# One plain pair instead of two ahead of the seven-product pairs of a channel mixer, with the first input sums made earlier

### What is the reference?

```python
h = np.maximum(xt @ w_tok1, 0.0) @ w_tok2        # token products
u = x + h.transpose(0, 2, 1)
h2 = np.maximum(u @ w_ch1, 0.0) @ w_ch2          # w_ch1 512x1536, w_ch2 1536x512
return (u + h2).astype(np.float32)
```

### What was edited?

The number of plain pairs goes from two to one, so pair 1 becomes a pair of seven products. The parked sums loaded are one pair lower at each place of the list: those of pair 1 take the place of those of pair 2, and so on; the places among the weights stay, and the last pairs follow at the end. For the first chunk, each of the four input sums on VectorE moves behind one of the last four token products, and their low and high parts behind the last of these, ahead of the first `h` unit; before, they stood behind the first and second `h` units. A dense unit that is alone in its window of eight steps has its quarters in steps 1, 3, 5, 6 instead of 1, 3, 5, 7 (windows 2 and 3 have such a unit).

```diff
-N_PLAIN = 2
+N_PLAIN = 1
...
+ALONE = (1, 3, 5, 6)
+
 def quanta_by(step):
 
     done = sum(4 * len(WINDOWS[at]) for at in WINDOWS if at < step // 8)
-    return done + 4 * len(WINDOWS.get(step // 8, ())) * (step % 8 + 1) // 8
+    own = 4 * len(WINDOWS.get(step // 8, ()))
+    return done + (sum(step % 8 >= at for at in ALONE) if own == 4 else own * (step % 8 + 1) // 8)
...
         channel_up_pieces(2, PH_P)
         for p in range(3, NP):
             channel_down_pieces(2 * p, 2 * p + 2)
-            sum_pieces(p + 1)
-        for g in range(NP + 1, N_PAIRS):
+            sum_pieces(p)
+        for g in range(NP, N_PAIRS):
             sum_pieces(g)
...
-                if u == ("h", 0, 1):
+                if u == ("p", 1, 1, KT - 1):
                     input_sums_high(0, range(4))
...
-            def input_sums(c):
+            def input_sum(c, i):
                 u = out_sb[c % 2]
                 b11, b12, b21, b22 = u[:, 0:2, 0:HC], u[:, 0:2, HC:CHUNK], u[:, 2:4, 0:HC], u[:, 2:4, HC:CHUNK]
                 dve.wait_ge(up_again, KT * (c + 1))
-                dve.tensor_tensor(t_raw(c, 0), b12, b11, ALU.subtract).then_inc(t_summed, 1)
-                dve.wait_ge(t_summed, 4 * c + 1)
-                dve.tensor_tensor(t_raw(c, 1), b22, t_raw(c, 0), ALU.subtract).then_inc(t_summed, 1)
-                dve.wait_ge(t_summed, 4 * c + 2)
-                dve.tensor_tensor(t_raw(c, 2), b21, t_raw(c, 1), ALU.subtract).then_inc(t_summed, 1)
-                dve.tensor_tensor(t_raw(c, 3), b22, b12, ALU.subtract).then_inc(t_summed, 1)
+                if i in (1, 2):
+                    dve.wait_ge(t_summed, 4 * c + i)
+                if i == 0:
+                    ins = dve.tensor_tensor(t_raw(c, 0), b12, b11, ALU.subtract)
+                if i == 1:
+                    ins = dve.tensor_tensor(t_raw(c, 1), b22, t_raw(c, 0), ALU.subtract)
+                if i == 2:
+                    ins = dve.tensor_tensor(t_raw(c, 2), b21, t_raw(c, 1), ALU.subtract)
+                if i == 3:
+                    ins = dve.tensor_tensor(t_raw(c, 3), b22, b12, ALU.subtract)
+                ins.then_inc(t_summed, 1)
...
-                if u == ("h", 0, 0):
-                    input_sums(0)
-                if u == ("h", 0, 1):
+                if u[:3] == ("p", 1, 1):
+                    input_sum(0, u[3])
+                if u == ("p", 1, 1, KT - 1):
                     input_sums_low(0, range(4))
...
                 if p == 4 and c + 1 < N_CHUNK:
-                    input_sums(c + 1)
+                    for i in range(4):
+                        input_sum(c + 1, i)
```

### What did one profiled run look like?

The page is one execution under the profiler, slowest core; times in us unless marked ns, Lnnn a source line. Parts: engine busy times, 40 slices in busy tenths (PEclk is TensorE's granted clock), DMA queues, the critical chain, the costliest instruction groups (busy, mean ns, idle before and its releaser), DMA issues.

```text
span 488.1 us, 8877 instructions
## 1 busy us (share of the span) xinstructions
PE 476.9 (98%) x3310; PEld 424.9 (87%) x3310; DVE 275.4 (56%) x650; ACT 208.5 (43%) x443; POOL 227.8 (47%) x244
## 2 busy tenths in 40 slices
PE   5999999999999999999999999999999999999997
PEld 4777889889888899998888998898898998999895
DVE  6778875886675327653221366556843559443324
ACT  5898876776673431113331343123422224242210
POOL 4554552643262679305886549975313222242200
PEclk9999999999999999999999999999999999999999
DMA  5764323432301333102675224343132111221002
GB/s 184 264 196 152 109 89 119 123 126 83 109 3 50 97 123 110 50 0 60 214 240 172 66 69 126 112 131 105 43 130 85 46 44 43 104 72 64 1 0 86
DMA packets 28364, 48.81 MB, mean 100 GB/s; under 512 B 3104, under 2 KB 9248, under 8 KB 28320
## 3 DMA queue, kind: packets, MB, share of 16 engines
q1 hardware_dynamic: 28176, 48.23, 31.0%
q10 hardware_dynamic: 144, 0.00, 0.0%
HBM read 41.93 MB, written 6.29 MB: 99 GB/s over the span
## 4 chain that ended last, share of the span: by engine, by line
PE 94%; DVE 3%; ACT 1%; issue 1%; DMA 1%; DVEq 0%; ACTq 0%
PE bank L1218 26%; PE bank L1219 25%; PE bank L1220 25%; PE bank L1300 5%; PE bank L1257 4%; PE bank L1233 3%; PE bank L1234 2%; PE bank L1292 1%; PE bank L1273 1%; PE bank L1506 1%; DVE masked L969 1%; DMA par_i<-params 1%; DVE q_st L953 0%; PE bank L1265 0%; DVE q_st L958 0%
## 5 line engine op out<-in xcount | busy, mean ns | idle before, releaser
L647 POOL TENSOR_TENSOR sw_lo<-stage,sw_hi 128x512 fp32r<-128x512 f32 x32 | 44.0, 1398 | 108.4 <-ACT sw_hi L735 108.4
L772 ACT ACTIVATE probs<-masked,small 128x288 f32<-128x288 f32 (+1 forms) x96 | 49.0, 512 | 32.2 <-DVE small L969 30.2
L609 POOL TENSOR_TENSOR k_lo<-k_raw,k_hi 128x512 fp32r<-128x512 f32 x23 | 29.7, 1292 | 60.2 <-ACT k_hi L701 60.2
L1218 PE MATMUL bank<-hch_hi,wc_hi 128*128 128x512 f32 x144 | 56.4, 392 | 0.0
L1219 PE MATMUL bank<-hch_lo,wc_hi 128*128 128x512 f32 x144 | 56.4, 392 | 0.0
L1220 PE MATMUL bank<-hch_hi,wc_lo 128*128 128x512 f32 x144 | 56.0, 389 | 0.0
L969 DVE CUSTOM_DVE_ANT_0 masked<-bank,masks 128x288 f32<-128x288 f32 (+1 forms) x96 | 40.7, 426 | 22.5 <-PE bank L1234 20.0
L1233 PE MATMUL bank<-k_hi,q_st 128*128 128x288 f32 (+1 forms) x96 | 34.7, 363 | 4.3 <-DVE q_st L953 3.6
L1143 DVE TENSOR_TENSOR st<-bank,st 128x512 f32<-128x512 f32 x16 | 11.1, 692 | 49.4 <-PE bank L1220 49.4
L751 ACT ACTIVATE hch_hi<-bank 128x256 fp32r<-128x256 f32 x16 | 6.1, 384 | 64.6 <-PE bank L1220 64.6
L628 POOL TENSOR_TENSOR wc_lo<-stage,wc_hi 128x512 fp32r<-128x512 f32 x24 | 32.2, 1343 | 2.0
(11 more groups left out here) (176 smaller groups left out, 1404.0 us busy)
## 6 DMA issues: line engine op xcount, KB each, us to landing
stage<-w_c SPq DMA_DIRECT2D x36, 256.0 KB, 2.9
stage<-parked SPq DMA_DIRECT2D x32, 256.0 KB, 2.6
k_raw<-kT SPq DMA_DIRECT2D x23, 256.0 KB, 2.8
q_raw<-qT SPq DMA_DIRECT2D x23, 256.0 KB, 3.2
v_sl<-vL SPq DMA_DIRECT2D x12, 264.0 KB, 3.1
parked<-sw_raw SPq DMA_DIRECT2D x6, 512.0 KB, 4.0
outT<-out_sb SPq DMA_DIRECT2D x11, 256.0 KB, 2.2
stage<-w_sp SPq DMA_DIRECT2D x12, 192.0 KB, 2.5
```

What stands on the lines that cost most here:

```text
L609: pool.tensor_tensor(k_lo[:, hs, c0:c0 + P], raw, k_hi[:, hs, c0:c0 + P], ALU.subtract).then_inc(k_ready, 1)
L647: pool.tensor_tensor(lo, staged(n), hi, ALU.subtract).then_inc(w_lo_ready, 1)
L772: act.activation(probs[:, n % N_PROB, 0:w], masked[:, n % N_MASKED, 0:w], ACT.Exp, bias=least[:, n % 8:n % 8 + 1], scale=-1.0).then_inc(ex ...
L1218: pe.matmul(out, a_hi, b_hi, start=first, stop=False, skip_group_check=skip)
```

### How long did it take before?

| | before |
|---|---|
| median of 3 runs | 489.25 us (489.13 to 489.81) |
| profiled execution | 489.97 us, span 488.1 us |
| TensorE busy (matmul) | 476.9 us, 98% |
| VectorE, ScalarE, GpSimd busy | 56%, 43%, 47% |
| granted TensorE clock, mean | 0.999 of full speed |
| chain that ended last | TensorE 94%, VectorE 3%, ScalarE 1%, issue 1%, DMA 1% |

### What did the forecast say?

TensorE was taken as never idle, so its work and any new wait count. Pair 2's second part moving from 316.05 to near 323.3 us, 7.2 us net including 0.45 us gained, gave 496.5 us, range 493.5 to 499.0 us.

### Did it help?

New time over old: 1.0148, so slower.

| | before | changed |
|---|---|---|
| median | 489.53 us (4 runs, 489.13 to 490.19) | 496.94 us (4 runs, 496.50 to 497.06) |
| span of the profiled execution | 488.1 us | 495.1 us |
| granted TensorE clock, mean | 0.999 | 0.993 |

The changed kernel takes 1.0148 times the time of before (95% interval 1.0136 to 1.0160). It is slower by 7.4 us.

A forecast was written before the change was run, and what follows sets the result against it.

The forecast's parts named there:

- The mechanism: ScalarE, reaching pair 3's sums near 310 us, sits until 321.1 us with the copy for pair 2 behind it.
- The size of the net loss, 7.2 us: Second part of pair 2 starts near 323.3 us instead of 316.05 us; 7.2 us net, containing the 0.45 us gained.
- The gain from moving two quarters of dense units one step earlier in the attention stage: Attention stage: moving two quarters by one step was taken as 0.1 us or less.
- The wait for the low input sums ahead of pair 1: TensorE ahead of pair 1: a wait of 1 to 2 us for the low input sums, contained in the net loss.
- The gain meant by the exchange: TensorE: one plain pair of 5.5 us becomes a pair of seven products of 5.0 us, about 0.45 us less.
- GpSimd without a break: GpSimd's staging queue: works without a break from 293 us on, so the place of the sums can't come sooner.

### Why was the prediction right, and why part of it by offsetting errors?

**The mechanism was right.** The prediction said that ScalarE would stand at the high part of pair 3's weight sums, with its copy for pair 2 behind it, because those sums now had a place in the staging list that GpSimd could not serve earlier, and that TensorE would stand in turn. That is the main cause of the slowdown. In the changed kernel ScalarE waited 8.50 and 1.42 us for the two halves, and TensorE 6.06 us for what hangs on the copy. With pair 3's sums staged four weight pieces earlier, and the later sums at their places of before, the kernel took 489.11 us in place of 496.94 us, where the kernel before took 489.99 us in the same series. With those sums staged late as in the changed kernel, but the copy alone moved ahead of their high part, it took 492.21 us. Taking away a plain pair brought ScalarE to the sums in that place at 308.5 us instead of 320.1 us, while the place itself, behind the same weight pieces, came only 1.7 to 2.1 us earlier.

**The size of the net loss, 7.2 us, was right by offset.** It was the difference of two starts of the second part of pair 2, 316.05 us before and 323.3 us foreseen. It started at 321.10 us, 2.2 us sooner, and then ran 1.8 us longer than the prediction had it. Three terms were off:

- The gain from moving two quarters of dense units one step earlier in the attention stage was put at 0.1 us or less. The two waits that the move takes away, 0.52 and 0.59 us ahead of the transposes at 33 and 45 us, stood in the trace of before and were not read. In the changed kernel the token products and all behind them stand 1.75 us earlier, of which 0.87 us are already there at the ninth score product. With this move alone, and two plain pairs as before, the kernel took 488.08 us against 489.99 us. That everything stood earlier is most of the 2.2 us: GpSimd's last piece ahead of the sums began 1.66 us sooner, and the second half of the sums was taken 2.10 us sooner, at 319.03 us. How much of the 0.87 us is the move's stays open.
- The granted clock was left out. TensorE idled from about 315.0 us; the clock was 1.00 to 318 us, 0.58 in the next microsecond and 0.50, the level of 1.2 GHz, from 319 us to nearly 325 us. The second part of pair 2 took 3.96 us instead of 2.16 us. With the wait filled by unneeded matmuls it took 2.26 us, with the clock at 1.00, and the kernel 495.00 us, 1.9 us less. The Trainium skill, "TensorE: Matmul & The Clock Gate", Part 1: The HAM clock gate, says that "the default state is throttled, and activity releases the throttle"; the trace agrees, with the fall in the idle stretch and the return to 1.00 at 325 us, after 4 us of matmuls.
- The wait for the low input sums ahead of pair 1 was put at 1 to 2 us and was 0.72 us. It moved nothing behind the long wait, since the second part of pair 2 hung on GpSimd's queue and not on when TensorE came there.

**The sum as measured**, by starts of TensorE in the two traces: 1.75 us earlier up to the plain pair; 0.59 us later from there to the first part of pair 2 (16.95 us against 16.36 us); 6.22 us more in the block ahead of the second part (8.96 us against 2.74 us); 1.80 us of slow clock. That is +6.86 us, against 7.0 us between the spans. The second and the third of these are not two separate costs: the start of the second part was set by GpSimd's queue, so a shorter stretch ahead of it would only have lengthened the wait.

**The gain meant by the exchange is small and paid away.** A plain pair was reckoned at 5.5 us and one of seven products at 5.0 us. The traces give 5.44 us and 5.09 us, so 0.35 us less, and the wait and slower start ahead of pair 1 cost 0.88 us (the two plain units last 6.36 us to the next start in place of 5.48 us). With 0.06 us in the two blocks between them this is the 0.59 us above. So even with the long wait gone, the change is 1.0 us slower than the kernel before with only the quarters moved (489.11 us against 488.08 us), and what makes it faster than before (489.99 us) at all is that move.

**GpSimd without a break** was right but for one gap in each kernel: 0.48 us ahead of 297.20 us before, 0.32 us between 291.45 us and 320.99 us in the changed one. In the changed kernel its subtraction of a weight piece took 1.26 to 1.33 us at most places and 1.60 to 1.66 us while VectorE made the input sums and their low parts. The Trainium skill, "SBUF — State Buffer", SBUF: two separate sides, says that the two engines share one pair of ports and that whichever starts first holds it for the whole instruction when VectorE has two SBUF inputs. The trace agrees that they slow each other, here by 0.3 us a subtraction, and one place fits a hold of the whole instruction: a VectorE subtraction of 512 columns that began at 308.75 us, 0.11 us behind one of GpSimd's of 1.33 us, took 1.77 us, where the same one at 327.05 us, with GpSimd idle, took 0.69 us.

### What carries over to other kernels?

When the number of steps ahead of a pipeline is cut, walk the list of staged loads and ask for each item which engine waits for it and when that engine now arrives; at a place of the list where ScalarE had waited 0.45 us, it came to wait 9.9 us. Don't put an early, cheap step that the bottleneck needs (a copy) behind a step of the same in-order engine that waits for a transfer and is needed later. And read the small waits of the bottleneck engine in the profile before: two rows of 0.5 us were worth more (0.8 us of that stretch in the trace) than the exchange of the products (0.35 us, and 0.88 us paid for it).

### What did the runs show that was not expected?

An idle stretch of 6.06 us cost TensorE 1.8 us more after it had ended, through the granted clock. In the kernel with the copy moved ahead, waits of 1.57 and 1.14 us, 7 us apart, left it at 1.00 in every stretch of 4 us from 304 to 332 us.

The first 15 us of the program vary: the ninth score product started at 15.38 us before and between 14.36 and 14.55 us in the traces of all the others. From 10 to 15 us the profile gives a granted clock of 0.50 in two of those and of 1.00 in the rest, but TensorE was no faster in the rest: right behind the start of the ninth product, matmuls of 288 columns follow each other every 0.24 us in all six traces (15.76, 16.00 and 16.24 us before), which is 1.2 GHz; later they do so every 0.13 to 0.14 us (30.23, 30.36 and 30.50 us before). So the clock that the profile shows for the first 15 us or so can't be taken at its word in these traces, and mean clocks of 0.989 and 0.999 of two executions need not mean different speeds. Differences of under 1 us between single traces of this kernel should not be read from their ends.
